# Attention and two feed-forward layers: layer 1's first projection interleaved with attention, and scores from split operands

**Profile.** One profiled execution on the slowest core, in us unless ns is written; L12 is line 12 of the kernel. 1 busy time (PEld: TensorE's weight loads), 2 busy tenths in 40 slices (PEclk: granted clock), 3 DMA queues, 4 the chain that ended last, 5 costly groups with the idle time before them and its releaser, 6 DMA issues.

```text
span 1077.3 us, 16242 instructions
## 1 busy us (share of the span) xinstructions
PE 1059.0 (98%) x5434; PEld 822.0 (76%) x5434; DVE 504.1 (47%) x977; ACT 376.0 (35%) x820; POOL 296.9 (28%) x230
## 2 busy tenths in 40 slices
PE   8999999999999999999999999999999999999998
PEld 4655565555788888888888899888888888888897
DVE  7788888887442322232322246752322322232332
ACT  5776676767422322332332233211211210211121
POOL 4243434431122222122222222322222222122222
PEclk9999999999999999999999999999999999999999
DMA  4233333331120000000000003310100100010010
GB/s 97 67 100 88 91 98 91 81 89 23 40 79 1 1 1 1 0 0 0 0 0 0 0 21 98 99 58 1 40 1 1 40 0 0 0 39 0 0 40 20
DMA packets 88613, 37.75 MB, mean 35 GB/s; under 512 B 63744, under 2 KB 82176, under 8 KB 88576
## 3 DMA queue, kind: packets, MB, share of 16 engines
q1 hardware_dynamic: 88576, 37.25, 12.6%
HBM read 32.52 MB, written 4.72 MB: 35 GB/s over the span
## 4 chain that ended last, share of the span: by engine, by line
PE 90%; DVE 4%; ACT 3%; issue 2%; SPq 0%; DMA 0%; ACTq 0%; DVEq 0%; POOL 0%
PE y L879 37%; PE hid L825 37%; PE score L627 5%; PE turn L640 4%; PE acc L659 3%; ACT prob L313 2%; DVE total_eps L481 2%; PE acc L649 1%; PE score L587 1%; DVE prob L492 1%; PE turn L587 1%; ACT prT L324 1%; PE turn L605 0%; DMA z_in<-in_z_prev 0%; DVE total_inv L486 0%
## 5 line engine op out<-in xcount | busy, mean ns | idle before, releaser
L954 POOL TENSOR_TENSOR g_lo<-g_raw,g_hi 128x512 fp32r<-128x512 f32 (+1 forms) x160 | 193.8, 1211 | 620.6 <-ACT g_hi L937 620.6
L937 ACT ACTIVATE g_hi<-g_raw 128x512 fp32r<-128x512 f32 (+1 forms) x160 | 94.3, 589 | 397.2 <-PE y L879 348.8
L825 PE MATMUL hid<-x_hi,w_lo 128*128 128x512 f32 (+1 forms) x480 | 177.8, 370 | 0.0
L825 PE MATMUL hid<-x_hi,w_hi 128*128 128x512 f32 (+1 forms) x480 | 177.6, 370 | 0.0
L825 PE MATMUL hid<-x_lo,w_hi 128*128 128x512 f32 (+1 forms) x480 | 176.9, 369 | 0.0
L990 DVE TENSOR_SCALAR part<-hid,alpha_in 128x512 f32<-128x512 f32 (+1 forms) x80 | 55.8, 697 | 244.2 <-PE hid L825 244.2
L984 DVE TENSOR_SCALAR part<-hid 128x512 f32<-128x512 f32 (+1 forms) x80 | 50.9, 637 | 189.0 <-PE hid L825 188.2
L931 ACT ACTIVATE part<-part,half_col 128x512 f32<-128x512 f32 (+1 forms) x80 | 54.6, 683 | 159.3 <-DVE part L984 158.9
L825 PEld LDWEIGHTS hid<-x_lo,w_hi 128*128 128x128 f32 x480 | 90.1, 188 | 16.7
L825 PEld LDWEIGHTS hid<-x_hi,w_hi 128*128 128x128 f32 x480 | 90.2, 188 | 16.6 <-ACT prob L313 0.2
L825 PEld LDWEIGHTS hid<-x_hi,w_lo 128*128 128x128 f32 x480 | 90.1, 188 | 16.0
(11 more groups left out here) (100 smaller groups left out, 1695.6 us busy)
## 6 DMA issues: line engine op xcount, KB each, us to landing
w_stage<-in_moe_w_in SPq DMA_DIRECT2D x20, 256.0 KB, 2.7
w_stage<-in_moe_w_out SPq DMA_DIRECT2D x20, 256.0 KB, 2.9
q_in<-in_q SPq DMA_DIRECT2D x32, 128.0 KB, 2.4
k_in<-in_k SPq DMA_DIRECT2D x32, 128.0 KB, 2.3
v_in<-in_v SPq DMA_DIRECT2D x32, 128.0 KB, 2.4
out<-w_stage SPq DMA_DIRECT2D x4, 1024.0 KB, 4.2
w_raw<-in_moe_w_in SPq DMA_DIRECT2D x12, 256.0 KB, 2.6
w_raw<-in_moe_w_out SPq DMA_DIRECT2D x12, 256.0 KB, 2.8
```

Of the source, the lines that this page charges most:

```text
L825: mm = pe.matmul(hid[:, f % RING, 0:size(b)], wgt[:, at], x[:, c, 0:size(b)], start=c == 0 and wgt is hi and x is x_hi, stop=c == KC - 1 a ...
L937: act.activation(g_hi[:, f % G_RING, 0:t], g_raw[:, f % 2, 0:t], ACT.Copy)\
L954: pool.tensor_tensor(g_lo[:, f % G_RING, 0:t], g_raw[:, f % 2, 0:t], g_hi[:, f % G_RING, 0:t].bitcast(F32), ALU.subtract)\
```

**Starting point.**

- time, median of 3 (lowest to highest): 1079.09 us (1079.04 to 1079.12)
- profiled execution: its own time, span: 1079.13 us, 1077.3 us
- busy: TensorE, VectorE, ScalarE, GpSimd: 98%, 47%, 35%, 28% of the span
- granted TensorE clock: 1.00
- chain that ended last: TensorE 90%, VectorE 4%, ScalarE 3%
- DMA: 37.75 MB, 35 GB/s over the span

**Reference program.**

```python
B, H, S, D = 4, 8, 576, 64                     # 2304 tokens, model width 512, feed-forward width 2048
a = softmax(where(causal, -1e9, q @ k.T / 8))  # per batch and head
local = a @ v
q_p = where(q > 0, q, exp(q) - 1) + 1
mem_out = (q_p @ M_prev) / (q_p @ z_prev + 1e-6)
x = g * mem_out + (1 - g) * local              # g = sigmoid(beta), per head; x: 2304 x 512
h = x @ w1_in
x = where(h >= 1, h, where(h <= -1, 0, (h + 1) ** 2 / 4)) @ w1_out
h = x @ w2_in
out = (max(h, 0) + alpha * min(h, 0)) @ w2_out
```

**Modification.** The host hands the inputs over in another layout: q and k already transposed, with each head's 64 rows twice, so that a contraction over 128 rows sees (value of q, remainder of q) against (k, k). Scores of a tile of 128 queries of one head are then two fp32r matmuls, one with the value of k and one with its remainder; a last tile holds the 64 remaining queries of both heads. ScalarE rounds q and k, VectorE and GpSimd make the remainders. The transposes of q and k are gone. x leaves PSUM directly as value and remainder.

Pairs 4 to 15 carry 574 of the 960 matmuls of layer 1's first projection, one or two at a time between the attention's own (`fill`). Each finished tile of h is copied from PSUM (three of four by ScalarE, one by VectorE) and stored in DRAM. After attention the other 386 follow, then all of layer 1's second projection, with h loaded back from DRAM, clipped, squared and split; layer 2 keeps the old order.

```diff
-                            if lo < hi:
-                                pe.matmul(score[:, at + lo:at + hi], q_diag[:, i, :], kT[:, lo:hi],
-                                          start=True, stop=hi < n)
...
+                        for n, k in enumerate((k_hi[par], k_lo[par])):
+                            pe.matmul(score(i), q_hl[par][:, a, t * P:t * P + P], k[:, a, 0:KEYS[i]],
+                                      start=n == 0, stop=False)
+                        pe.matmul(psum[:, BANK[i], t * P:t * P + P], ident16[:], hide16[:],
+                                  start=False, stop=True).then_inc(s_score, 1)
...
+                def rest_of_q(p):
+                    dve.wait_ge(s_qhi, p + 1)
+                    low_half = slice(D, P)
+                    dve.scalar_tensor_tensor(q_hl[p % 2][low_half].rearrange("p a q -> p (a q)"),
+                                             q_raw[low_half].rearrange("p a q -> p (a q)"), 1.0 / D ** 0.5,
+                                             q_hl[p % 2][low_half].bitcast(F32).rearrange("p a q -> p (a q)"),
+                                             ALU.mult, ALU.subtract).then_inc(s_qlo, 1)
...
+        def feed(pe, steps):
+
+            for u in islice(fed, steps):
+                n, step = divmod(u, STEPS)
...
+                if step == 0:
+                    copied(pe, n - 2)
...
+                mm = pe.matmul(hid1(n), w[:, f, c * P:c * P + P], x[:, c, at:at + t],
+                               start=step == 0, stop=step == STEPS - 1)
...
+                def fill(p, steps):
+                    if p >= 4:
+                        feed(pe, steps)
...
+                for p in range(PAIRS):
+                    ahead = live(p + 1)
+                    spare = 0 if ahead else 4
+                    turn_prob(p, 0, 1)
                     scores(p, 7)
+                    fill(p, 2)
+                    turn_prob(p, 1, 1)
                     scores(p, 8)
+                    fill(p, 2 + spare)
+                    turn_prob(p, 2, 1)
+                    memory(p, 0)
+                    if ahead:
+                        scores(p + 1, 0)
+                    fill(p, 2 + spare)
+                    values(p, 0)
...
+        def spill_h(sp, n):
+            copied(sp, n)
+            sp.dma_start(spill[n, :, 0:size(n // FT)], stage[:, n % STAGE, 0:size(n // FT)])\
+              .then_inc(s_spill[n % STAGE], 16)
...
+            def clip(dve, n):
+                t = size(n // FT)
+                dve.wait_ge(s_hload[n % H_RING], 16 * (n // H_RING + 1))
+                after(dve, s_g, n - 1)
+                dve.tensor_scalar(part[:, n % 2, 0:t], h_in[:, n % H_RING, 0:t], -1.0, 1.0, ALU.max, ALU.min)\
+                   .then_inc(s_part, 1)
...
+            def feed_tensor(pe):
+                feed(pe, STEPS * NH - LEFT)
...
+                for n in range(NH):
+                    project(n)
+                for b in range(BLOCKS):
+                    for f in range(FT + LAG):
+                        if f < FT:
+                            hidden2(FT * b + f)
+                        if f >= LAG:
+                            project(NH + FT * b + f - LAG)
```

More of the change, by code:

```diff
@@ L10 @@
 from contextlib import ExitStack
+from itertools import count, islice
 import concourse.bass as bass
@@ L25 @@
 PAIRS = B * H // 2
-QT = S // D
-KT = -(-S // P)
+HP = H // 2
+KT = 5
 TAIL = S - (KT - 1) * P
 MAIN = S - TAIL
[L30 to L42, removed]
+QPAD = MAIN + P
+HIDE = -1e30
+TILES = [(0, 0), (0, 1), (0, 2), (1, 0), (1, 1), (1, 2), (0, 3), (1, 3), (None, 4)]
+NT = len(TILES)
+KEYS = [S if a is None else P * (t + 1) for a, t in TILES]
+PROB_AT = [sum(QPAD if a is None else P * (t + 1) for a, t in TILES[:i]) for i in range(NT + 1)]
+BANK = [2, 0, 1, 2, 0, 1, 0, 2, 0]
+TAIL_AT = 224
+HALF_S = S // 2
+FREED = [-1, 0, 0, 1, 2, 3, 5, 4, 7]
+GROUPS = [(0, 1, 2), (3, 4, 5), (6,), (7,), (8,)]
+NG = len(GROUPS)
+TURNS = [[(0, 0), (1, 0), (2, 0), (1, 1)], [(2, 1), (2, 2), (3, 0), (4, 0)], [(5, 0), (4, 1), (5, 1), (5, 2)],
+         [(6, j) for j in range(4)], [(7, j) for j in range(4)], [(8, j) for j in range(4)], [(8, 4)]]
+TURN_TILE = [max(i for i, _ in blocks) for blocks in TURNS]
+USES = [("phi", 0), ("tail", 0)]
+for _p in range(PAIRS):
+    for _g in range(6):
+        USES.append((_g, _p))
+    if _p + 1 < PAIRS:
+        USES.append(("phi", _p + 1))
+    USES.append(("tail", _p + 1))
+USE = {use: n for n, use in enumerate(USES)}
+PIECE = [(0, 384), (384, 192)]
 T, DM, FF = B * S, H * D, 2048
@@ L49, with after, size, fused_kernel @@
 FT = FF // P
-WT = DM + DM
-EARLY = PAIRS - 4
-RING = 4
+RING = 1536
+STEPS = KC * 3
+NH = BLOCKS * FT
+FED = 3 * FT
+LEFT = STEPS * FED - 2
+STAGE = 4
 G_RING = 3
+H_RING = 4
 LAG = 3
[L55 to L71, removed]
+def after(eng, sem, value):
+    if value > 0:
+        eng.wait_ge(sem, value)
+def size(b):
+    return SHORT if b == BLOCKS - 1 else NB
+def fused_kernel(nc, qT_in, kT_in, q_nat_in, v_in_, m_in_, z_in_, beta, w1_in, w1_out, w2_in, w2_out, alpha, out):
     out_v = out.rearrange("(t p) m -> p t m", p=P)
+    spill = nc.dram_tensor("spill", (NH, P, NB), F32).ap()
     top = ExitStack()
@@ new lines, in fused_kernel @@
+        flat = psum[:].rearrange("p b n -> p (b n)")
+        s_alpha = sem("s_alpha")
+        s_half = sem("s_half")
+        s_av = sem("s_av")
+        s_xhi = sem("s_xhi")
+        s_xlo = sem("s_xlo")
+        s_wstage = [sem(f"s_wstage{i}") for i in range(STAGE)]
+        s_whi = sem("s_whi")
+        s_wlo = sem("s_wlo")
+        s_h = sem("s_h")
+        s_hact = sem("s_hact")
+        s_hdve = sem("s_hdve")
+        s_spill = [sem(f"s_spill{i}") for i in range(STAGE)]
+        x_ctx = ExitStack()
@@ L120, in fused_kernel @@
[L120 to L127, removed]
+            v_nat = [sb(f"v_nat{i}", [P, KT, 2, D]) for i in range(2)]
+            m_diag = [sb(f"m_diag{i}", [P, P]) for i in range(2)]
@@ L128, in fused_kernel @@
+            z_row = sb("z_row", [P, 2, D])
+            phiT = [sb(f"phiT{i}", [P, S]) for i in range(2)]
+            prob = sb("prob", [P, PROB_AT[NT]])
+            prT0 = sb("prT0", [P, 2, 6, P])
+            prT1 = sb("prT1", [P, 2, KT, P + TAIL])
             ident = sb("ident", [P, P])
+            hide = sb("hide", [P, P])
+            hide2 = sb("hide2", [P, D])
             ident16 = sb("ident16", [P, P], BF16)
-            hide = sb("hide", [P, D])
-            hide16 = sb("hide16", [P, D], BF16)
@@ L132, in fused_kernel @@
[L132 to L144, removed]
@@ L151, in fused_kernel @@
-            s_q = [sem(f"s_q{i}") for i in range(2)]
+            s_q = sem("s_q")
             s_k = sem("s_k")
-            s_z = [sem(f"s_z{i}") for i in range(2)]
+            s_qn = sem("s_qn")
+            s_z = sem("s_z")
             s_vm = [sem(f"s_vm{i}") for i in range(2)]
+            s_qhi = sem("s_qhi")
+            s_qlo = sem("s_qlo")
+            s_khi = sem("s_khi")
+            s_klo = sem("s_klo")
             s_neg = sem("s_neg")
@@ L166, in fused_kernel @@
             s_exp = sem("s_exp")
+            s_inv = sem("s_inv")
             s_scaled = sem("s_scaled")
[L168 to L172, removed]
-            def attend_sync(sp):
[L176 to L231, removed]
-                pair(PAIRS // 2 - 1, 0, weights=False, two_ahead=False)
@@ new lines, in fused_kernel, with score, prob_tile, turn @@
+            s_turn = sem("s_turn")
+            s_turn_sb = sem("s_turn_sb")
+            s_phiT = sem("s_phiT")
+            def score(i):
+                if i == NT - 1:
+                    return flat[:, TAIL_AT:TAIL_AT + S]
+                return psum[:, BANK[i], 0:KEYS[i]]
+            def prob_tile(i):
+                return prob[:, PROB_AT[i]:PROB_AT[i] + KEYS[i]]
+            def turn(n):
+                return psum[:, 3 + n % 2, :]
+            def live(p):
+                return 0 <= p < PAIRS
@@ L293, in attend_gpsimd, with rest_of_k @@
-                with pool.Fori(1, PAIRS // 2 - 1) as n:
-                    for par in range(2):
-                        pair(n, par)
-                pair(PAIRS // 2 - 1, 0, weights=False, two_ahead=False)
+                def rest_of_k(p):
+                    pool.wait_ge(s_khi, p + 1)
+                    after(pool, s_score, NT * (p - 1))
+                    pool.tensor_tensor(k_lo[p % 2][:], k_raw[:], k_hi[p % 2][:].bitcast(F32), ALU.subtract)\
+                        .then_inc(s_klo, 1)
@@ L298, in attend_scalar @@
+                for p in range(-2, PAIRS):
+                    if live(p + 1):
+                        times_z(p + 1)
+                        times_norm(p + 1)
+                    if live(p + 2):
+                        negatives(p + 2)
+                        rest_of_k(p + 2)
+                    if 0 <= p < 4:
+                        for f in range(4 * p, 4 * p + 4):
+                            split_lo(pool, f, wa_lo, wa_hi)
             def attend_scalar(act):
```

(227 more changed lines are left out.)

1095 lines of the change are left out of this document (507 added, 588 removed).

**Outcome.** Run time went up by 5.8%.

The kernel after takes 1141.93 us (1140.39 to 1144.39), the kernel before 1079.07 us beside it: a ratio of 1.0585, 95% interval 1.0563 to 1.0607. It is slower by 63 us.

What follows compares the result with a forecast made beforehand. TensorE was to bound the kernel except pairs 0 to 3, paced by VectorE: attention 385 us, 386 first-projection matmuls 66, second projection 199, layer 2 397, tail 4, stage changes 4, giving 1055 us, range 1034 to 1079.

Steps and rivals of the forecast that it cites:

- the saving on TensorE: Attention pairs: cheaper scores (4.9 to 3.8 us) and ten of 40 transposes gone cut TensorE's 15.9 us to about 13.5.
- small waits: Pairs 4 to 15: TensorE-bound at 24.5 us each, 24.8 with these waits included.
- layer 2: Second stage, TensorE-bound with nothing delaying its matmuls: 397 us, plus 4 us of tail.
- pairs 0 to 3 at 18 us each: Attention pairs without moved matmuls: VectorE gets more work and sets their pace, 4 x 18 = 72 us.
- layer 1's second projection at 199 us: Stretch after layer 1's first projection, h loaded back from DRAM: 199 us in the sum.
- 4 us for all changes of stage: Waits where the kernel passes from one stage to the next: 4 us in the sum.
- a way to end slower: Layer 1's second projection, fed from DRAM at half the former time per tile, starves: kernel 1085 us; slower given 0.13.
- the start at 18 us: Start of the kernel: the first turn of probabilities comes at 18 us.

**Why the prediction was wrong.**

The prediction was 1055 us, faster; the kernel takes 1141.9 us, 63 more than the kernel before and 87 more than forecast. Of the 87, 38.6 lie in the pairs 0 to 3 (the four pairs of heads that carry no moved matmuls), 39.2 in layer 1's second projection and the stretch just ahead of it, and 10.6 in the start. The main cause is work that was put beside the critical chain in the two places where TensorE has nothing to cover a wait: the split of layer 1's input weights into value and remainder in the pairs 0 to 3, and, around layer 1's second projection, h loads behind stores and the split of layer 2's output weights. With the first left out the kernel took 1117.8 us, with the second put right or left out 1117.0, with both 1089.8, which is 52 of the 63 us.

- **Right: the saving on TensorE.** Fewer and cheaper score matmuls and fewer transposes were to make a pair 24.8 us with its 11 us of moved matmuls. It takes 25.1, so 14.1 us of its own against 16.76 before: some 32 us gained over twelve pairs. That the pair came out so close is in part luck. TensorE's own work was forecast at 13.5 us and is 12.6; small waits were put at 0.3 us and are 1.5, nearly all for VectorE's copies of h out of PSUM.
- **Right: layer 2.** 397 us were forecast for it and 4 for a tail, 397.2 were measured with the tail, to the end of the span.
- **Wrong: pairs 0 to 3 at 18 us each.** The step took VectorE's pace from its busy time, with the duration of each operation as it was before. They take 27.6 us. VectorE is busy for 83.3 / 4 = 20.8 us of it, part of which is standing still beside GpSimd: with the split's subtractions on GpSimd gone, one group of three scalings fell from 3.65 to 1.06 us and the kernel by 10.2 us. The rest is waiting: VectorE runs in order, so a weight tile that had not landed (2.07 us in one pair) held back the row maxima behind it, ScalarE's exponentials behind those, and TensorE's products with v behind those. Without the whole split a pair takes 20.9 us in the mean and the kernel 24.2 us less. The Trainium skill has a rule for the first half: on the page "SBUF — State Buffer", section "Who interferes with whom", VectorE in a two-port mode, which `tensor_scalar` can enter, contends with GpSimd for a shared pair of ports; whoever issues first has it for the whole instruction, and the other blocks. The trace agrees in that each of the three scalings ends just after one of GpSimd's three subtractions, the last at 80.72 us after 80.50; that they ran in such a mode no run shows.
- **Part of the price, not the first cause: the clock.** TensorE's granted clock has a mean of 0.83 in those pairs, a mix of its two levels (1.2 and 2.4 GHz), and the products with v took 2.62 us there against 1.51 in the later pairs. Its fall follows from the waits: with the weight split left out, a pair ran at 1.00 with no matmul added and took 19.9 us in place of 27.6. TensorE was busy for 12.6 us of it, against 15.7 at 0.88, so the clock is worth about 3.2 of those 7.7 us at most, and the rest is waiting. With dummy matmuls in TensorE's gaps the clock was 1.00 and the kernel 4.6 us faster. The Trainium skill, page "TensorE: Matmul & The Clock Gate", Part 1, says that activity releases the throttle; this run shows that too. That a pair still took 26.0 us there proves little, since with the dummies TensorE was busy for 23.3 us of it.
- **Wrong: layer 1's second projection at 199 us, with 4 us for all changes of stage.** The step counted TensorE's matmuls alone. The stretch takes 230.5 us, and the one before it 73.7 instead of 66. The prediction named this as a way to end slower, at 30 us, close to the 31.5 measured, but by the wrong mechanism, so the size is luck: in the middle of the stretch h from DRAM keeps up (TensorE is busy for 168.1 us of 170). The time goes at the head, where a load is queued behind a store that waits for ScalarE, and in the last block of narrow tiles, 43.5 us for 23 us of matmuls. With the loads ahead and the second weight set left out the kernel took 25.0 us less, and the block 31.1 us.
- **Wrong: the start at 18 us.** The first turn of probabilities comes at 28.6 us (at 15.49 in the kernel before). Moving one waiting exponential on ScalarE brought 2.3 us, within the spread of the runs; the chain through four engines behind it was not taken apart, so this cause stays open.

Still open: with both causes out the kernel takes 1089.8 us, 0.95% more than the kernel before, and that is not a time to be had by another placing alone, since those runs leave the weight splits out and the kernel before does them. The trace of the run with both out says where it still lies above the forecast: 10.1 us in the start (28.1), 13.6 in the pairs 0 to 3 (85.6, so 21.4 each), 5.4 in the other pairs, 4.0 in the rest of the first projection, 10.9 in the second (209.9), and 7.8 below it in layer 2. No run explains these remainders further.

**What to carry to other kernels.**

Work moved off the limiting engine has to be placed, not only counted: where that engine has no filler work of its own, a wait on another engine has nothing to hide behind. Before putting an operation into an engine's program, look at what stands behind it, when its data lands (and what stands ahead of its load in the DMA queue), and, for VectorE, what GpSimd runs at that time. A stage split in two gets a new head and tail; cost its first tiles and its narrow ones by the whole chain, not by the matmuls.

**What the runs showed of the hardware.**

Short VectorE operations beside a row of GpSimd operations went in turns with them, one for one. Three scalings that take 0.35, 0.41 and 0.47 us in a later pair (308.67 us) took 1.03, 1.36 and 1.41 us beside three subtractions on GpSimd that end at 78.02, 79.23 and 80.50 us; each scaling ends 0.1 to 0.2 us after one of them:

```profile
77.07 1.03 DVE L577 TENSOR_SCALAR prob<-prob,total_inv,rest 128x128 f32<-128x128 f32 x1
78.02 1.36 DVE L577 TENSOR_SCALAR prob<-prob,total_inv,rest 128x256 f32<-128x256 f32 x1
79.31 1.41 DVE L577 TENSOR_SCALAR prob<-prob,total_inv,rest 128x384 f32<-128x384 f32 x1
```

So what such an operation cost here was set by the GpSimd operation that it met more than by its own length. VectorE's maximum of two SBUF tiles (128x512) took 0.69 us alone and 1.27 us beside a GpSimd subtraction (601.31 to 602.60 us); VectorE's timeline in the kernel after:

```profile
515.36 0.69 DVE L858 TENSOR_TENSOR h_in<-h_in,part 128x512 f32<-128x512 f32 x1 [0.79 <-ACT part L851]
...
601.88 1.27 DVE L858 TENSOR_TENSOR h_in<-h_in,part 128x512 f32<-128x512 f32 x1 [0.98 <-ACT part L851]
```
